# Score matmuls of a head pair issued in turn, alternating between the row halves of the array

**Profiler page.** One profiled execution on the slowest core, in us unless ns is written; L12 is line 12 of the kernel. 1 busy time (PEld: TensorE's weight loads), 2 busy tenths in 40 slices (PEclk: granted clock), 3 DMA queues, 4 the chain that ended last, 5 costly groups with the idle time before them and its releaser, 6 DMA issues.

```text
span 864.3 us, 13013 instructions
## 1 busy us (share of the span) xinstructions
PE 778.2 (90%) x4652; PEld 723.5 (84%) x4652; DVE 561.6 (65%) x616; ACT 412.8 (48%) x473; POOL 138.3 (16%) x162
## 2 busy tenths in 40 slices
PE   1999899999924999999398999999999999999997
PEld 0999899999824999999377889888898889889986
DVE  7576665656584667676227856776677666775676
ACT  3222222222203554555056657756766567656771
POOL 4354434443211122212000000000000000000000
PEclk9998886968956999999698999999999999999999
DMA  6264644645116576757300101100000010000100
GB/s 125 62 147 98 136 108 99 143 97 129 44 31 225 187 250 199 248 185 245 93 14 1 36 1 37 37 0 36 18 18 28 8 36 0 36 0 1 38 1 36
DMA packets 117880, 69.87 MB, mean 81 GB/s; under 512 B 91113, under 2 KB 112890, under 8 KB 117856
## 3 DMA queue, kind: packets, MB, share of 16 engines
q1 hardware_dynamic: 110736, 58.40, 24.6%
q0 software_dynamic: 2304, 6.23, 2.0%
q10 hardware_dynamic: 4816, 4.93, 1.6%
HBM read 57.82 MB, written 12.58 MB: 81 GB/s over the span
## 4 chain that ended last, share of the span: by engine, by line
PE 44%; DVE 4%; ACT 2%; issue 1%; ACTq 0%; DVEq 0%
PE ps_h L1324 7%; PE ps_h L1326 7%; PE ps_h L1325 7%; PE ps_res L1340 7%; PE ps_res L1341 7%; PE ps_res L1342 7%; PE ps_h L1315 1%; ACT h L1398 1%; DVE n L1452 1%; DVE n L1450 1%; DVE g_lo L1456 1%; ACT e L1402 0%; DVE g_hi L1454 0%; DVE e L1463 0%; DVE n L1467 0%
## 5 line engine op out<-in xcount | busy, mean ns | idle before, releaser
L1340 PE MATMUL ps_res<-wout_hi,g_hi 128*128 128x384 f32 x352 | 120.8, 343 | 4.2 <-DVE g_lo L1442 4.2
L1341 PE MATMUL ps_res<-wout_lo,g_hi 128*128 128x384 f32 x352 | 120.2, 341 | 0.0
L1342 PE MATMUL ps_res<-wout_hi,g_lo 128*128 128x384 f32 x352 | 120.1, 341 | 0.0
L1398 ACT ACTIVATE h<-ps_h 128x512 f32<-128x512 f32 x96 | 56.7, 599 | 130.2 <-PE ps_h L1326 108.7
L1324 PE MATMUL ps_h<-x_hi,win_hi 128*128 128x512 f32 x288 | 114.8, 399 | 1.9 <-DVE x_lo L1428 1.4
L1326 PE MATMUL ps_h<-x_hi,win_lo 128*128 128x512 f32 x288 | 114.7, 398 | 0.0
L1325 PE MATMUL ps_h<-x_lo,win_hi 128*128 128x512 f32 x288 | 114.5, 398 | 0.0
L1463 DVE TENSOR_SCALAR e<-h 128x2048 f32<-128x2048 f32 x24 | 29.5, 1228 | 86.2 <-ACT h L1398 86.2
L1467 DVE SCALAR_TENSOR_TENSOR n<-e 128x2048 f32<-128x2048 f32 x24 | 55.0, 2293 | 45.6 <-ACT e L1402 45.6
L1340 PEld LDWEIGHTS ps_res<-wout_hi,g_hi 128*128 128x128 f32 x352 | 66.8, 190 | 5.3 <-DVE g_lo L1442 4.6
L428 ACT ACTIVATE rT<-ps_rT 128x512 f32<-128x512 f32 x24 | 14.3, 597 | 119.0 <-PE ps_kT L478 119.0
(11 more groups left out here) (187 smaller groups left out, 1691.7 us busy)
## 6 DMA issues: line engine op xcount, KB each, us to landing
w_in<-in_moe_w SPq DMA_DIRECT2D x18, 1536.0 KB, 6.7
r_in<-in_r SPq DMA_DIRECT2D x24, 192.0 KB, 2.8
k_in<-in_k SPq DMA_DIRECT2D x24, 192.0 KB, 3.4
v_in<-in_v SPq DMA_DIRECT2D x24, 192.0 KB, 3.8
x_rows<-x_out ACTq DMA_DIRECT2D x24, 192.0 KB, 1.9
x<-x_rows SPq DMA_DIRECT2D x6, 768.0 KB, 4.5
out_rows<-res SPq DMA_DIRECT2D x24, 192.0 KB, 1.9
w_stage<-in_moe_w_in SPq DMA_DIRECT2D x24, 128.0 KB, 3.0
```

The costliest lines, as they stand in the source:

```text
L1340: nc.tensor.matmul(dst, g_hi[:, q % 2, f, toks], wout_hi[:, at, :], start=lead, stop=False)
L1341: nc.tensor.matmul(dst, g_hi[:, q % 2, f, toks], wout_lo[:, at, :], start=False, stop=False)
L1342: mm = nc.tensor.matmul(dst, g_lo[:, q % 2, f, toks], wout_hi[:, at, :], start=False, stop=end)
L1398: nc.scalar.activation(h2[:, q % 2, f, :], ps_h2[f][:], ACT.Copy).then_inc(h2_ready[f], 1)
```

**Old kernel.**

- median of 3 runs: 875.32 us (872.24 to 878.29)
- span of the profiled execution: 864.3 us
- TensorE busy, whole span: 778.2 us (90%)
- TensorE busy, 235 to 500 us: 217.22 us, mean granted clock 0.89
- TensorE busy, 500 to 864 us: 355.39 us, mean granted clock 1.00
- score matmuls, 23.0 to 230.7 us: 384 instructions, 272 ns median of one
- TensorE idle ahead of the transposes of r_dec, 24 to 235 us: 10.0 us, ended by VectorE's k_dec
- VectorE idle ahead of the masks, ended by the scores: 5.3 us, 13 times
- mean granted clock, 24 to 60, 60 to 90, 90 to 130 us: 1.00, 0.80, 0.88
- mean granted clock, 130 to 170, 170 to 200, 200 to 235 us: 0.75, 0.68, 0.94

**Task.**

```python
def _attn_ref(r, k, v, w, u):            # B, H, S, D = 4, 8, 768, 48
    for t in range(S):
        kt, vt, rt = (k[:, :, t], v[:, :, t], r[:, :, t])
        cur = np.einsum('bhd,bhe->bhde', u[None] * kt, vt)
        y[:, :, t] = np.einsum('bhd,bhde->bhe', rt, state + cur)
        state = w[None, :, :, None] * state + np.einsum('bhd,bhe->bhde', kt, vt)

x = attention.transpose(0, 2, 1, 3).reshape(B * S, H * D)   # 3072 x 384
x = moe(x)       # skip gate, 8 experts, top 1
return (g @ w_out)   # h = x @ w_in (384 -> 2048); g = h * tanh(softplus(h))
```

**Change tried.** The loops over the row half g and the pair q change places. Before, the four pairs of the upper half were issued and then the four of the lower half; now each pair issues its two heads one after the other, one in each half. Both waits for the masked tiles of the chunk before stand ahead of the loop, and each half's semaphore is raised by its matmul of the last pair.

```diff
                 for g in range(2):
                     pe.wait_ge(att_ready[g], done(i - 1))
-                    rows = slice(g * SLOT, g * SLOT + D)
-                    for q in range(PAIRS):
-                        cols = slice(q * P, (q + 1) * P)
+                for q in range(PAIRS):
+                    cols = slice(q * P, (q + 1) * P)
+                    for g in range(2):
+                        rows = slice(g * SLOT, g * SLOT + D)
                         mm = nc.tensor.matmul(ps_att[g][:, cols], kT[rows, c % 2, cols], rT[rows, c % 2, cols],
                                               start=True, stop=True)
-                    mm.then_inc(att_done[g], 1)
+                        if q == PAIRS - 1:
+                            mm.then_inc(att_done[g], 1)
```

**Outcome.** The edit saved 2.9% of the run time.

The kernel got faster: 847.93 us (847.66 to 848.81, 4 runs) against 873.9 us (872.24 to 878.29, 4 runs) before, a ratio of 0.9712 (95% interval 0.966 to 0.9763), or 26.0 us less by the medians. The profiled execution of the changed kernel has a span of 846.0 us with a mean granted clock of 0.947; that of the kernel before has 864.3 us with 0.928. The two traces thus show 18.3 of the 26 us: executions of the kernel before differ by much more than those of the changed one, and the profiled one was among its shorter.

What follows compares the result with a forecast made beforehand. In the usual attention chunk VectorE's x_out, r_dec and k_dec were taken to bound the loop, not the scores; 3 to 6 us gained at low clock, mostly eaten by more low stretches, gave no change: 874 us, range 863 to 889.

Steps and rivals of the forecast that it cites:

- The scores are off the loop in the usual chunk: Attention stage, usual chunk: VectorE's x_out, r_dec and k_dec, 2.53 us, fill the 2.76 us gap; scores end 0.48 us early.
- The scores get shorter, to 0.9 to 1.3 us: Scores of a chunk: alternating halves lets loads or matmuls of the two halves overlap, 1.71 us becoming 0.9 to 1.3.
- The direct gain, 3 to 6 us: Low-clock chunks without a TensorE wait: about 1.2 us freed in each of three or four, plus the last chunk.
- The clock takes most of the gain back: Waits before the transposes lengthen towards 1 us, bringing more low stretches, some 1.5 us per chunk, eating most of the gain.
- the way to a real gain: Low stretches of the attention stage: faster scores shorten them, ending near 864 us; faster by over 1% given 0.17.

**Why the prediction was wrong.**

**The time.** 874 us was forecast, within 863 to 889; 847.93 us was measured, where the kernel before takes 873.9. The main cause is TensorE's granted clock, which alternating the halves raised where the forecast had it fall: in the traces, the attention stage spends 67 us at 1.2 GHz before the change (mean 0.83 over 196 us) and 28 us after it (mean 0.92 over 177 us). That is worth up to 19 us, and the last chunk's scores begin 18.9 us earlier (229.26 and 210.40 us); from there to the end the two traces take 635.0 and 635.6 us. Three executions of the kernel before that came near the changed kernel's mean clock over the whole span (0.941 to 0.945 beside its 0.943 to 0.947) took 850.48, 850.63 and 855.66 us, only 2 to 8 us more than it.

**The scores are off the loop in the usual chunk: right.** The claim was that x_out, r_dec and k_dec on VectorE (2.53 us of work) fill the time from from_chunk to the next transposes, and that shorter scores would only lengthen the wait. The time between them stayed 2.76 us, the wait grew from 0.48 to 1.02 us, and the chunk stayed at 7.7 us.

**The scores get shorter, to 0.9 to 1.3 us: right.** 1.71 us became 1.16. The Trainium skill, TensorE: Matmul & The Clock Gate, Part 3: Packing small matmuls, says that a weight load overlaps matmuls in flight only where the row group differs, and that small matmuls in different row groups run at the same time. The trace agrees in kind: in the first 0.2 us of the scores two instructions are in flight after the change and one before it. The gain is less than two: 1.16 us is not half of 1.71.

**The direct gain, 3 to 6 us: about right in kind, and small.** It was counted where TensorE does not wait, 1.2 us for a chunk at the low clock. Measured, such scores went from 3.09 to 2.08 us, 1.0 us, and at full clock they gain 0.55. The 2 to 8 us between executions of the two kernels at about the same clock bound the direct gain and hold the 3 to 6. In a pair of kernels in which TensorE hardly waits the 0.55 us counts in all 24 chunks, 13 us.

**The clock takes most of the gain back: the step that failed.** The prediction read a low stretch behind a 0.48 us wait and concluded that longer waits bring more of them, 1.5 us each, enough to eat the gain. The waits did more than double, from 10.0 to 22.7 us in sum, but eight low stretches began behind a wait before the change and eight after it, and the time at 1.2 GHz fell by more than half. The reading took the wait for the whole cause. The runs show that the order of the scores counts beside it:

- Low stretches do follow waits, and fewer do when the waits are filled: with three unneeded 128 x 128 matmuls in each chunk the changed kernel went from 847.93 to 840.17 us, and its stage from 0.92 to 0.98. With three of eight score matmuls left out and no overlap, the scores were as short and the waits as long as after the change, and the kernel took 889.62 us beside 872.46, at a clock of 0.68 in the stage; so shorter scores alone do not bring the gain. In both runs the amount of TensorE's work changed too, so they do not show the wait alone to be at work.
- With scores issued one half after the other the clock falls with no wait at all. With the decay made a chunk earlier TensorE waited for it once in the stage, 0.3 us, and with sequential scores it ran at 0.64 over 25 us in which it was busy throughout; that kernel took 852.59 us, and with alternated halves 819.82. With two filling matmuls added the sequential one took 845.44 us at 0.93 in the stage, the alternated one 820.16 us at 1.00.

The change lengthened the waits, which brought no more low stretches, and it removed those that began without a wait, almost 38 us of the 67. They were there to be read: at a batch start of the kernel before, TensorE fell to 1.2 GHz at about 129 us, in the scores of a chunk that followed from_chunk and gate, and stayed there for some 17 us of unbroken work. The last wait had ended at 122.43 us, and from_chunk at 126.17 us was at full speed again (1.88 us). The prediction used these rows as the place where shorter scores pay 1.2 us a chunk and did not ask what had brought the clock down in them. Its sentence on the way to a real gain, that faster scores shorten the low stretches themselves, named 864 us; what happened is that way, with 26 us in place of that sentence's 10.

The Trainium skill, TensorE: Matmul & The Clock Gate, HAM oscillation — how this bites in real kernels, puts the fall of the clock down to idle gaps between bursts of matmuls. The waits in its example are of 3 to 5 us. Here low stretches begin behind waits of 0.48 to 2.15 us, alike in kind but shorter; and the stretch at 0.64 with TensorE busy throughout is a fall that this rule does not cover.

**What stays open.** Where within a batch the clock is won is not settled: alternating only in its first and last chunk took 863.38 us, only in the four inner ones 860.28 us, beside 873.48, so each part brings about half. Nor do the runs say which property of the sequential scores counts: their 48 rows, the single half at work, or simply less work in the same time. The last would also fit the two runs with filling matmuls and the one with matmuls left out, and was not tested apart from the overlap.

**What to carry to other kernels.**

- Two groups of matmuls on part of the rows (48 here), in different row halves and with their results in different PSUM banks, are worth queueing near each other: eight matmuls went from 1.71 to 1.16 us, and blocks of two heads were nearly as good (1.26 us) as strict turns.
- Before calling a shortened piece of TensorE's work worthless because a wait takes it up, look at the granted clock over the whole stage, and ask of each low stretch what ran before it: a wait, or unbroken work such as the sequential scores here. Both have to be weighed, since one change can lengthen the waits and still raise the clock.
- A doubled wait is then worth removing: the decay made one chunk earlier took the changed kernel from 847.93 to 819.82 us, 28 us for waits that summed to 22.7.

**What the runs showed of the hardware.**

- TensorE can be busy without a gap and be held at 1.2 GHz: 16.70 of 16.70 us at a granted clock of 0.50 in the kernel before, and 25.00 of 25 us at 0.64 with the decay made earlier, both with scores on 48 rows issued one half after the other and no waits.
- Leaving out three of eight matmuls of a group made a kernel 17 us slower (889.62 against 872.46 us), and adding six unneeded instructions of 128 x 128 to each chunk made one 8 us faster (840.17 against 847.93 us).
- The same kernel can be granted different clocks from one execution to the next: the kernel before took 850.48 us at a mean clock of 0.945 and 885.53 us at 0.891. At a stage clock of 1.00 four executions of another lay within 2 us (819.63 to 821.55).
- The overlap of two row halves does not grow evenly with the changes of half: the 16 instructions take 1.71 us with one change, 1.26 with three and 1.16 with seven.
